# Attention, dense layer and routed experts in one kernel: two output halves, one probability buffer, and other waits at the start and between the stages

**Profile.** One profiled execution on the slowest core, in us unless ns is written; L12 is line 12 of the kernel. 1 busy time (PEld: TensorE's weight loads), 2 busy tenths in 40 slices (PEclk: granted clock), 3 DMA queues, 4 the chain that ended last, 5 costly groups with the idle time before them and its releaser, 6 DMA issues.

```text
span 614.0 us, 11594 instructions
## 1 busy us (share of the span) xinstructions
PE 582.3 (95%) x3394; PEld 493.1 (80%) x3394; DVE 391.0 (64%) x1105; ACT 241.2 (39%) x594; POOL 242.2 (39%) x299
## 2 busy tenths in 40 slices
PE   8999999999979999999999999999999987888883
PEld 6677777777758998998998999999899865666662
DVE  4776766767671121785587388387479876577771
ACT  4675766757662122112112112111312531666661
POOL 4767566675651110231222022032123332166664
PEclk9999999999998999999999999999999999999997
DMA  6333424345211302001000100200204312998600
GB/s 170 95 110 109 142 83 136 114 105 143 85 46 52 114 1 104 1 1 70 35 1 36 68 0 0 103 0 0 103 1 177 149 69 69 421 408 330 248 18 16
DMA packets 42458, 60.37 MB, mean 98 GB/s; under 512 B 25709, under 2 KB 29933, under 8 KB 39232
## 3 DMA queue, kind: packets, MB, share of 16 engines
q1 hardware_dynamic: 40576, 57.60, 27.8%
q0 software_dynamic: 1856, 2.44, 1.2%
HBM read 50.36 MB, written 11.45 MB: 101 GB/s over the span
## 4 chain that ended last, share of the span: by engine, by line
PE 78%; issue 5%; DVE 4%; DMA 3%; POOL 3%; ACT 2%; SPq 2%; POOLq 1%; DVEq 1%; ACTq 0%
PE psS L1398 37%; PE psS L1253 12%; PE psT L1305 8%; PE psT L1440 8%; PE psO L1283 7%; PE psS L1440 4%; POOL wL L633 2%; DMA rows<-token_list 2%; POOL raw L661 1%; DMA raw<-wexp 1%; DVE wL L1107 1%; PE psS L1461 1%; DMA qbd<-qT 1%; ACT prob L736 0%; ACT wH L835 0%
## 5 line engine op out<-in xcount | busy, mean ns | idle before, releaser
L1398 PE MATMUL psS<-xsH,WH 128*128 128x384 f32 x432 | 146.1, 338 | 4.2 <-DVE xsL L976 3.0
L1398 PE MATMUL psS<-xsH,WL 128*128 128x384 f32 x432 | 144.9, 335 | 0.0
L1398 PE MATMUL psS<-xsL,WH 128*128 128x384 f32 x432 | 144.9, 335 | 0.0
L625 POOL TENSOR_TENSOR hL<-hmax,hH 128x384 fp32r<-128x384 f32 x36 | 43.8, 1218 | 208.0 <-ACT hH L800 198.2
L985 DVE SCALAR_TENSOR_TENSOR dot_junk<-xo,w9b 128x512 bf16<-128x512 f32 x135 | 104.9, 832 | 0.0
L1253 PE MATMUL psS<-kd,qbd 128*128 128x512 f32 (+7 forms) x320 | 90.9, 416 | 1.4 <-ACT prob L736 1.2
L557 POOL TENSOR_SCALAR prob<-prob,rinv 128x576 f32<-128x576 f32 (+2 forms) x144 | 78.2, 560 | 33.7 <-DVE rinv L917 33.6
L1398 PEld LDWEIGHTS psS<-xsH,WH 128*128 128x128 f32 x432 | 81.2, 188 | 4.9 <-POOL WL L562 3.2
L922 DVE TENSOR_REDUCE nmax<-psS 128x1 f32<-128x576 f32 (+2 forms) x144 | 64.2, 484 | 31.5 <-PE psS L1253 28.3
L1398 PEld LDWEIGHTS psS<-xsL,WH 128*128 128x128 f32 x432 | 81.4, 188 | 0.2
L1398 PEld LDWEIGHTS psS<-xsH,WL 128*128 128x128 f32 x432 | 81.4, 188 | 0.0
(11 more groups left out here) (179 smaller groups left out, 827.3 us busy)
## 6 DMA issues: line engine op xcount, KB each, us to landing
raw<-wexp SPq DMA_DIRECT2D x24, 1024.0 KB, 8.7
wst<-wpack SPq DMA_DIRECT2D x16, 384.0 KB, 4.3
kraw<-kT SPq DMA_DIRECT2D x16, 288.0 KB, 3.3
qbd<-qT SPq DMA_DIRECT2D x32, 144.0 KB, 3.6
out<-xo SPq DMA_DIRECT2D x18, 256.0 KB, 2.1
x_rows<-xo SPq DMA_DIRECT2D x18, 256.0 KB, 2.3
vd<-v_main SPq DMA_DIRECT2D x16, 256.0 KB, 2.9
w9b<-w SPq DMA_DIRECT2D x1, 2304.0 KB, 9.9
```

The lines of the kernel that those rows point to most:

```text
L625: pool.tensor_tensor(hL[:, j, :], hmax[j % 2][:], f32(hH[:, j, :]), ALU.subtract).then_inc(h_lo, 1)
L1398: last = pe.matmul(psS[:, m, 0:TB], w_up(wb, m, kc, j), xb[:, kc, :], start=(kc == 0 and r == 0), stop=(kc == DC - 1 and r == 2))
```

**Old kernel.**

- median of three runs: 620.25 us
- the three runs: 617.16, 620.25, 620.32 us
- the profiled execution: 616.26 us, span 614.0 us
- granted TensorE clock: 0.992 of full
- busy: PE, PEld: 582.3 us (95%), 493.1 us (80%)
- busy: DVE, ACT, POOL: 391.0 (64%), 241.2 (39%), 242.2 us (39%)
- chain that ended last: PE 78%, issue 5%, DVE 4%, DMA 3%, POOL 3%, ACT 2%

**Computes.**

```python
mask = block_i >= block_j                       # blocks of 64 keys, 9 blocks
scores = np.where(mask, scale * q @ k.T, -1e9)
attn = softmax(scores) @ v                      # 4 batches x 8 heads x 576 x 64
x = attn.transpose(0, 2, 1, 3).reshape(2304, 512)
h = np.maximum(np.maximum(x @ w1, x @ w2), x @ w3)          # 768 wide
x = h @ w_out
do = x @ w_skip > 0
e = argmax(x @ w_gate); gate = softmax(x @ w_gate)[e]
out = x;  out[do] = x + gate * (np.maximum(x @ e_w1[e], 0) @ e_w2[e])   # 8 experts, 1024 wide
```

**Change tried.**

- `yo` has two halves; tile i uses half i % 2. `put_set` is raised once more at the first output, so `combine(i)` waits for `put_rows(i-1)` in place of `put_rows(i)`. GpSimd takes a branch to send the right half.
- The two probability buffers become one, with second places for blocks 0 and 1. The memory freed lets `xsH` and `xsL` lie beside the attention's tiles; the split of x for block 0 moves from after attention into the last pair of the loop.
- The first dense block waits for the 12 units of up weights, and for all 16 before its down products.
- Only the halves of `qbd` that no load writes are zeroed, and the query loads wait for no zeroing; the first scores do. The keys of pair 0 are scaled before the constants are made, without the wait for all zeroed tiles. There are fewer tiles to zero.

```diff
+        xsH = sb("xsH", [P, DC, TB], F32R, ab)
+        xsL = sb("xsL", [P, DC, TB], F32R, ab)
...
-        prob = [sb(f"prob{t}", [P, PCOLS], F32, a) for t in range(2)]
+        prob = sb("prob", [P, PCOLS + 2 * P], F32, a)
...
-        yo = sb("yo", [P, D], F32, tail)
+        yo = sb("yo", [P, 2, D], F32, tail)
...
+        def p_off(t, b):
+            return PCOLS + P * b if t == 1 and b < 2 else POFF[b]
...
             load_k(0, 0)
-            sp.wait_ge(bd_zero, 1)
             load_q(0, 0)
             load_weights(0)
             load_k(1, 1)
-            sp.wait_ge(bd_zero, 2)
             load_q(1, 1)
...
+            scale_k(0, 0)
             pool.wait_ge(zeroed, NZERO)
             pool.affine_select(out=ident[:], in_=ident[:], compare_op=ALU.not_equal, fill=1.0, base=0,
...
-            for t in range(2):
-                scale_k(t, t)
+            scale_k(1, 1)
             normalise(0, 0)
...
+            pool.wait_ge(w_split, WUNITS)
             moe_block(0, route=False, late=False)
...
             pool.wait_ge(y_done, 1)
-            put(idx_early)
+            pool.sem_inc(put_set, 1)
+            put(0, idx_early)
...
-                put_count = known(pool, i)
+                put_count = known(pool, i + 1)
+                odd = known(pool, i % 2)
                 pool.wait_ge(slots_ready, 1)
                 pool.wait_ge(y_out, sent)
                 put_rows(i)
                 pool.wait_ge(slots_ready, 1)
                 pool.wait_ge(put_set, put_count)
                 pool.wait_ge(y_done, done)
-                put(rows_put)
+                with pool.If(odd):
+                    put(1, rows_put)
+                with pool.Else():
+                    put(0, rows_put)
...
-            def pair(n, t):
+            def pair(n, t, last=False):
                 probs_odd(n, t, 1)
                 probs_odd(n, t, 3)
+                if last:
+                    x_hi_part(0, range(0, 2))
                 exps(n + 1, 1 - t, 0)
                 exps(n + 1, 1 - t, 1)
                 probs_odd(n, t, 5)
+                if last:
+                    x_hi_part(0, range(2, 4))
                 exps(n + 1, 1 - t, 2)
                 evacuate_x(n)
...
             probs_odd(NPAIR - 1, 1, 1)
-            act.wait_ge(s_done, NS * NPAIR)
-            x_hi_part(0)
...
                 probs_even(n, t, 2)
+                if last:
+                    split_x(0, range(0, 2))
                 for b in GROUPS[1]:
...
                 split_weights(n + 1)
+                if last:
+                    split_x(0, range(2, 4))
 
             for t in range(2):
-                dve.memset(qbd[t][:], 0.0).then_inc(bd_zero, 1)
+                dve.memset(qbd[t][0:HD, :, HD:P], 0.0).then_inc(bd_zero, 1)
+                dve.memset(qbd[t][HD:P, :, 0:HD], 0.0).then_inc(bd_zero, 1)
...
             probs_even(NPAIR - 1, 1, 0)
-            split_x(0)
...
-                dve.scalar_tensor_tensor(yo[:], psT[:, 1, :], gate.bitcast(F32),
+                dve.scalar_tensor_tensor(yo[:, ds(i % 2, 1), :].rearrange("p o d -> p (o d)"),
+                                         psT[:, 1, :], gate.bitcast(F32),
...
+            pe.wait_ge(bd_zero, 4)
             scores_ready(0, 0)
...
                 for tt in range(TT):
+                    if first and tt == 0:
+                        pe.wait_ge(w_split, WUNITS)
...
-            pe.wait_ge(w_split, WUNITS)
+            pe.wait_ge(w_split, NW * DC)
             moe_block(0, route=False)
```

More of the change, by code:

```diff
@@ L161, in build @@
         b = ab.enter_context(ExitStack())
-        xsH = sb("xsH", [P, DC, TB], F32R, b)
-        xsL = sb("xsL", [P, DC, TB], F32R, b)
         m0 = [sb(f"m0_{t}", [P, TB], F32, b) for t in range(2)]
@@ L332, in build @@
         block = ctx.enter_context(nc.Block())
-        NZERO = 5 + 2 * 5 + 2
+        NZERO = 5 + 5 + 1 + 2
         NCONST = 4
@@ L357, in x_chunk @@
             return xT[:, ds(TB // XC * i, TB // XC), kc, :]
+        def p_off(t, b):
+            return PCOLS + P * b if t == 1 and b < 2 else POFF[b]
         def p_tile(t, b):
-            return prob[t][:, POFF[b]:POFF[b] + KEYS[b]]
+            return prob[:, p_off(t, b):p_off(t, b) + KEYS[b]]
         def s_set(t, g):
@@ L514, in _, with scale_k @@
                 pool.memset(ap, 0.0).then_inc(zeroed, 1)
-            for t in range(2):
-                for b in range(0, NBLK, 2):
-                    pool.memset(prob[t][:, POFF[b] + KEYS[b]:POFF[b] + P * CHUNKS[b]], 0.0).then_inc(zeroed, 1)
+            for t, b in [(0, b) for b in range(0, NBLK, 2)] + [(1, 0)]:
+                pool.memset(prob[:, p_off(t, b) + KEYS[b]:p_off(t, b) + P * CHUNKS[b]], 0.0).then_inc(zeroed, 1)
+            def scale_k(n, t):
+                loaded = known(pool, 8 * (n - t) + 16)
+                before = known(pool, NS * n - NS)
+                if not (isinstance(n, int) and n == 0):
+                    pool.wait_ge(zeroed, NZERO)
+                pool.wait_ge(k_in[t], loaded)
+                if not (isinstance(n, int) and n < 2):
+                    pool.wait_ge(s_done, before)
+                pool.tensor_scalar(kd[t][:], kraw[t][:], float(HD) ** -0.5, 1.0, ALU.mult, ALU.mult).then_inc(k_scaled, 1)
+            scale_k(0, 0)
             pool.wait_ge(zeroed, NZERO)
@@ L535, in _ @@
                       allow_small_or_imprecise_dtypes=True).then_inc(consts, 1)
[L537 to L546, removed]
             def normalise(n, t):
@@ L677, in gather_first, with put @@
                 ).then_inc(gathered, 16)
-            def put(rows_of_tile):
+            def put(half, rows_of_tile):
                 pool.indirect_dma_start(
                     out=out, out_offset=bass.IndirectOffsetOnAxis(ap=rows_of_tile[:, 0:1], axis=0),
-                    in_=yo[:], in_offset=None, bounds_check=TOKENS - 1, oob_is_err=False,
+                    in_=yo[:, half, :], in_offset=None, bounds_check=TOKENS - 1, oob_is_err=False,
                 ).then_inc(y_out, 16)
@@ L753, in probs_odd, with x_hi_part @@
                 done.then_inc(pt_act, 1)
-            def pair(n, t):
+            def x_hi_part(i, kcs=range(DC)):
+                for kc in kcs:
+                    act.activation(pieces(xsH[:, kc, :]), x_chunk(i, kc), ACT.Copy).then_inc(xs_hi, 1)
+            def pair(n, t, last=False):
                 probs_odd(n, t, 1)
                 probs_odd(n, t, 3)
+                if last:
+                    x_hi_part(0, range(0, 2))
                 exps(n + 1, 1 - t, 0)
@@ L771, in _ @@
                     pair(2 * i + t, t)
-            pair(NPAIR - 2, 0)
+            pair(NPAIR - 2, 0, last=True)
             def gate_sum(T, tt):
@@ L778, in gate_sum @@
                                accum_out=se[tt][:]).then_inc(se_done, 1)
-            def x_hi_part(i):
-                for kc in range(DC):
-                    act.activation(pieces(xsH[:, kc, :]), x_chunk(i, kc), ACT.Copy).then_inc(xs_hi, 1)
             def evacuate_rows(i, tt, route=True):
@@ L934, in split_weights, with split_x, pair @@
                 dve.tensor_copy(WH[:, ds(p, 1), :].rearrange("p o n -> p (o n)"), wst[:]).then_inc(w_hi, 1)
-            def pair(n, t):
+            def split_x(i, kcs=range(DC)):
+                for kc in kcs:
+                    dve.wait_ge(xs_hi, DC * i + kc + 1)
+                    dve.tensor_tensor(pieces(xsL[:, kc, :]), x_chunk(i, kc), pieces(f32(xsH[:, kc, :])), ALU.subtract).then_inc(xs_done, 1)
+            def pair(n, t, last=False):
                 probs_even(n, t, 0)
@@ L1303, in transposes @@
                         for b in range(b0, b0 + nb):
-                            off = POFF[b] + c * P
-                            last = pe.transpose(psT[:, (t + u) % 2, col:col + P], prob[t][:, off:off + P], ident[:])
+                            off = p_off(t, b) + c * P
+                            last = pe.transpose(psT[:, (t + u) % 2, col:col + P], prob[:, off:off + P], ident[:])
                             col += P
```

**Outcome.** New time over old: 0.984, so faster.

The changed kernel takes 608.44 us (median of four runs, 607.39 to 609.5) against 618.7 us (616.35 to 620.32) before: ratio 0.984, 95% interval 0.9814 to 0.9866, so 10.3 us less. (The 620.25 us above is the median of the first three runs before; a fourth took 616.35 us.) The two profiled executions lie closer together, 607.6 us of span against 614.0, 6.4 us: the one before is at the quick end of its kernel's runs, the one after at the late end. Executions of one kernel differ with the mean granted clock: in later runs of the kernel before, those at 0.992 have spans of 614.4 to 614.9 us and those at 0.988 of 617.3 to 619.3; the four of the changed kernel lie at 0.993 to 0.997. So part of the 10.3 us is probably stretches at the lower clock that the kernel before had outside its traced execution; where they lay, no trace shows.

What follows compares the result with a forecast made beforehand. The kernel was taken as bound by TensorE (95% busy), with gains only where it stands still: 1.2 (start) + 3.0 (passage) + 5.5 (tail) = 9.7 us off 620.25 us, predicting 610.5 us, between 605 and 616 in eight cases of ten.

Steps and rivals of the forecast that it cites:

- The tail, forecast 5.5 us: Tail of expert tiles: VectorE's waits before each combine shrink once the row-list semaphore is set a tile earlier; 5.5 us off.
- the forecast's discount: Tail: of 10.8 us of waits only 5.5 us taken, for first tiles' waits on memory and GpSimd's added branch.
- The passage, forecast 3.5 us less 0.5: Attention to dense layer: waits for x and weights shrink, about 3.5 us off, less some 0.5 for eight moved operations.
- the same microseconds: Passage: the first dense matmuls' 4.2 us of waits and their weight loads' 3.2 us were held to overlap largely.
- The start, forecast 1.2 us: Kernel start: query load no longer waits for zeroing; about 1.2 us off, less if the scaled keys come next.
- the load's 3.15 us: Start: duration of the query tile's load in the profile before, between its 1.03 us zeroing and the first scores.
- One probability buffer, forecast no new wait: Attention pairs: one buffer adds no wait; blocks 0 and 1 keep two places, others are read before the next exponentials.
- The forecast's way to the slower side: Single buffer delays exponentials half a microsecond in 15 pairs, tail waits on weights return: near 624 us; slower given 0.05.

**Why the prediction was right.**

Forecast were 9.7 us off, to 610.5 us (605 to 616); measured are 10.3 us off, 608.44 us. The main cause is two waits taken away: VectorE's wait in the tail for GpSimd's row list (4.6 us less in the tail of the trace) and TensorE's wait, between attention and the dense layer, for the low part of x and the last split weights (4.8 us less there). The forecast named both. That the sum fits within 0.6 us is partly luck: the start gave about nothing in place of 1.2 us, the passage gave more than was put down, and the two traces lie only 6.4 us apart; the rest of the 10.3 us is probably a lower granted clock in the other executions before, which no trace shows.

**The tail, forecast 5.5 us.** This is the largest part. VectorE combined each tile's output only after GpSimd had sent the next gather and copied the row list. With the change of the tail alone the kernel took 612.17 us against 618.03 (5.9 us), and the tail in the trace became 4.8 us shorter; with the old wait put back alone into the changed kernel it took 616.04 us, and its tail 121.1 us against 117.9 before. So the two halves without the earlier signal give nothing. One tile before (timeline, in brackets idle time and what ended it):

```profile
579.38 0.75 DVE L1192 SCALAR_TENSOR_TENSOR yo<-psT,rows,x_keep 128x512 f32<-128x512 f32 x1 [1.39 <-issue]
...
581.25 0.66 PE L1456 MATMUL psS<-ident,hid 128*128 128x128 f32 x4 [1.47 <-DVE hid L1122]
...
582.46 5.41 POOL L633 TENSOR_TENSOR wL<-raw,wH 128x2048 fp32r<-128x2048 f32 x1 [0.36 <-issue]
...
587.37 2.65 DVE L1107 TENSOR_TENSOR wL<-raw,wH 128x2048 fp32r<-128x2048 f32 x1 [1.30 <-ACT wH L835]
```

and after:

```profile
572.62 1.20 PE L1482 MATMUL psS<-wH,xgL 128*128 128x512 f32 x4 [0.66 <-DVE xgL L1128]
...
574.69 0.74 DVE L1208 SCALAR_TENSOR_TENSOR yo<-psT,rows,x_keep 128x512 f32 x1
...
579.17 4.62 POOL L637 TENSOR_TENSOR wL<-raw,wH 128x2048 fp32r<-128x2048 f32 x1
...
582.19 3.76 DVE L1123 TENSOR_TENSOR wL<-raw,wH 128x2048 fp32r<-128x2048 f32 x1 [1.29 <-ACT wH L847]
583.85 0.76 PEld L1482 LDWEIGHTS psT<-wL,hidH 128*128 128x128 f32 x4 [0.39 <-POOL wL L637]
```

The 1.39 us are gone, but a tile became only 0.83 us shorter (14.83 to 14.00 us). The sooner VectorE is done, the more its split of weights overlaps the one on GpSimd: from 2.65 to 3.76 us, and TensorE has two new waits behind it, 0.66 us for the low part of the gathered x and 0.39 us for weights. The kernel with the old wait put back bears this out: where the same split lasted 3.78 us, TensorE's matmuls waited 0.65 us for the low part of x, and one tile later, where it lasted 2.65 us, they did not.

```profile
553.53 3.78 DVE L1122 TENSOR_TENSOR wL<-raw,wH 128x2048 fp32r<-128x2048 f32 x1 [1.29 <-ACT wH L846]
...
557.97 1.19 PE L1481 MATMUL psS<-wH,xgL 128*128 128x512 f32 x4 [0.65 <-DVE xgL L1127]
...
569.62 2.65 DVE L1122 TENSOR_TENSOR wL<-raw,wH 128x2048 fp32r<-128x2048 f32 x1 [1.29 <-ACT wH L846]
...
572.96 1.15 PE L1481 MATMUL psS<-wH,xgL 128*128 128x512 f32 x4
```

So the forecast's discount, from 10.8 us of waits to 5.5 us, was about the right size for a reason that was half wrong: it named loads from memory and the branch, and what took the rest in the steady tiles was the two engines in each other's way.

**The passage, forecast 3.5 us less 0.5.** Right in mechanism, undersized: 4.8 us in the trace, less 0.5 to 0.8 in the last pair; with the passage alone changed the kernel took 614.39 us, 3.6 us off. What was left out of the sum is TensorE's clock behind the wait. The stretches around the passage before (us, busy time and instructions of PE, PEld, DVE, ACT, POOL, then the granted clock, the DMA share, GB/s):

```profile
175.00:185.00 10.00, 6.96 (x56) 5.82 (x56) 6.74 (x15) 5.31 (x18) 6.12 (x10) 0.95 0.01 2
185.00:195.00 10.00, 10.00 (x71) 9.12 (x71) 1.67 (x3) 1.26 (x3) 0.00 (x0) 0.88 0.00 0
```

and after:

```profile
175.00:185.00 10.00, 9.32 (x74) 7.66 (x73) 7.27 (x21) 7.46 (x25) 6.22 (x10) 1.00 0.09 35
185.00:195.00 10.00, 8.92 (x74) 7.79 (x71) 1.68 (x3) 2.29 (x6) 1.31 (x2) 1.00 0.00 0
```

The 3.04 us of standing still were followed by matmuls at the lower of the two levels, 1.2 in place of 2.4 GHz; of the 4.8 us, 4.8 - 3.04 = 1.8 us are that. The forecast also took the two waits, for x and for the weights, as the same microseconds, and that is truer than it was meant: with either one put back alone (all weights awaited first, or the split of x behind the scores) the passage was about as long as before, 20.0 and 19.6 us against 14.9 (19.7 before). Before, the first subtraction for x ran beside the split of the last weights:

```profile
180.45 1.80 POOL L562 TENSOR_TENSOR WL<-wst,WH 128x768 fp32r<-128x768 f32 x1
180.86 2.28 DVE L976 TENSOR_TENSOR xsL<-xT,xsH 128x384 fp32r<-128x384 f32 x2 [0.78 <-ACT xsH L783]
...
182.82 0.41 PE L1398 MATMUL psS<-xsH,WH 128*128 128x384 f32 x1 [3.04 <-DVE xsL L976]
```

Two subtractions in 2.28 us, where one alone takes 0.55. The releaser named in the brackets was itself held by the other one.

**The start, forecast 1.2 us.** Wrong. The step that failed was to carry the load's 3.15 us over to an earlier issue. In the profile after, the load took 5.43 us, the first scores came at 7.50 us in place of 6.13, and TensorE, idle for 1.83 us behind its warming matmuls, was granted the lower clock. The stretch before and after:

```profile
8.00:12.00 4.00, 2.80 (x10) 1.52 (x9) 3.26 (x8) 2.23 (x7) 0.83 (x2) 1.00 0.96 240
```

```profile
8.00:12.00 4.00, 4.00 (x9) 1.91 (x8) 1.29 (x2) 0.27 (x1) 0.67 (x1) 0.59 0.99 224
```

With only the query loads waiting for the zeroing again, the first scores came at 6.2 us and the kernel took 607.15 us, 1.3 us less, which the runs do not part from none. Over eight traces the early issue put the first scores at 5.7 to 7.5 us and the old order at 6.1 to 6.6: the gain of the start is about nothing. What makes the early load slow in some executions was not tried apart.

**One probability buffer, forecast no new wait.** Shown: with the passage alone changed, the time from the first to the last score grew by 0.8 us over 15 pairs, and with the split of x taken out of the last pair it was 169.7 us against 169.5 before. The forecast's way to the slower side, half a microsecond in each pair, did not come.

The parts add up within the intervals: 5.9 us with the tail alone and 3.6 us with the passage alone make 9.5 of the 10.3 us.

**What to carry to other kernels.**

A wait that the profile puts down to "issue" can be a semaphore that another engine raises late in its own order of work; read the code for what that engine does first, and raise the semaphore a round earlier with one more buffer. Where two waits end together, undo each alone before giving the gain to one, and price a stop of TensorE with the matmuls behind it that may run at the lower clock. Not every stop brings it: in the tail before TensorE stood still for 2.26 us in one tile and about 1.5 us in the others, and its granted clock was 1.00 throughout (187.3 to 607 us). When an engine is freed sooner, look what it will now run beside: here 0.56 of 1.39 us a tile came back as a contest between VectorE and GpSimd.

**What the runs showed of the hardware.**

Of two subtractions with both inputs in SBUF, one on VectorE and one on GpSimd, the one that began later was held up: on VectorE 0.55 us became 1.81 us beside a 1.80 us operation on GpSimd, and 2.28 us became 3.76 us beside one of 4.62 us, which it outlasted by 2.16 us. That one on GpSimd, begun first, lost nothing: it took 4.62 us as well in the last tile, with no such subtraction on VectorE beside it. Where GpSimd's began 1.34 us behind one of 2.28 us on VectorE it took 5.41 us. This looks like one waiting for the other rather than both running slower, though no run was made for it. GpSimd's own instruction that sends an indirect DMA took 1.04 us alone, or when it began 0.01 us ahead of such a subtraction on VectorE, and 3.10 us when it began 0.10 us behind it; it then ended 0.92 us after the subtraction did. The Trainium skill, page "GPSIMD Engine Reference", section "8. Key points", says that GpSimd shares its SBUF interfaces with VectorE and contends with VectorE's instructions that have two SBUF inputs. These rows agree; the low part of the hidden values, whose one input lies in PSUM, kept its 0.69 us beside the same work on GpSimd.
